# Stage 1's hidden chunk squared by VectorE inside its PSUM bank

## The edit

VectorE's square of stage 1 becomes one scalar_tensor_tensor, max(pre, 0) times `act_out`, that reads the chunk's PSUM bank and writes the result back into it. The low half is then the bank minus `hidden_hi`. `hidden` is no longer used in stage 1. ScalarE's relu into `act_out` waits for the square of two chunks before, instead of for its low half, and VectorE's square has no wait for the low half. TensorE may write a bank again once the low half of the chunk in it is done, instead of once its relu is done; the first two gate chunks of stage 2 wait in the same way. Stage 2's own chunks are as before, under the name `finish2`.

```diff
 # ScalarE, step1
                 if not known(s, 2):
-                    act.wait_ge(hidden_lo_done, s - 1)
+                    act.wait_ge(hidden_done, s - 1)
                 act.activation(act_out[:, f % 2, 0:w], bank[f % BANKS][:, 0:w], ACT.Relu).then_inc(act_done, 1)
 # VectorE
-            def finish(s, f, w, product):
-
+            def finish1(s, f, w):
+
+                pre = bank[f % BANKS][:, 0:w]
                 dve.wait_ge(act_done, s + 1)
-                if not known(s, 2):
-                    dve.wait_ge(hidden_lo_done, s - 1)
-                dve.tensor_tensor(hidden[:, f % 2, 0:w], *product, ALU.mult).then_inc(hidden_done, 1)
+                dve.scalar_tensor_tensor(out=pre, in0=pre, scalar=0.0, in1=act_out[:, f % 2, 0:w],
+                                         op0=ALU.max, op1=ALU.mult).then_inc(hidden_done, 1)
+                dve.wait_ge(hidden_done, s + 1)
+                dve.wait_ge(hidden_hi_done, s + 1)
+                dve.tensor_tensor(hidden_lo[:, f % SLOTS, 0:w], pre, f32(hidden_hi[:, f % SLOTS, 0:w]),
+                                  ALU.subtract).then_inc(hidden_lo_done, 1)
+
+            def finish2(s, f, w):
+
+                dve.wait_ge(act_done, s + 1)
+                dve.wait_ge(hidden_lo_done, s - 1)
+                dve.tensor_tensor(hidden[:, f % 2, 0:w], bank[2 * (f % 2) + 1][:, 0:w], act_out[:, f % 2, 0:w],
+                                  ALU.mult).then_inc(hidden_done, 1)
                 dve.wait_ge(hidden_done, s + 1)
                 dve.wait_ge(hidden_hi_done, s + 1)
                 dve.tensor_tensor(hidden_lo[:, f % SLOTS, 0:w], hidden[:, f % 2, 0:w],
...
 # VectorE, tile1
-                    r = act_out[:, f % 2, 0:w]
-                    finish(F1 * t + f, f, w, (r, r))
+                    finish1(F1 * t + f, f, w)
...
 # VectorE, tile2
-                    finish(s, f, w, (bank[2 * (f % 2) + 1][:, 0:w], act_out[:, f % 2, 0:w]))
+                    finish2(s, f, w)
...
 # TensorE, up1
                 if not known(s, BANKS):
-                    pe.wait_ge(act_done, s - BANKS + 1)
+                    pe.wait_ge(hidden_lo_done, s - BANKS + 1)
 # TensorE, up2
                 if known(t, 1) and f < 2:
-                    pe.wait_ge(act_done, s)
+                    pe.wait_ge(hidden_lo_done, STEPS1 - 2 + 2 * f)
```

## The program it belongs to

```python
# N = 6016 tokens, C = d_model = 256; d_ff is 2048 in stage 1 and 1536 in stage 2
qn = q / (norm(q, axis=1) + 1e-6);  kn = k / (norm(k, axis=1) + 1e-6)
a = softmax(kn.T @ qn / tau)              # 256 x 256
x = (v @ a)                               # 6016 x 256
h = np.maximum(x @ w_in, 0.0)             # stage 1
x = h * h @ w_out
xn = x / sqrt(mean(x * x) + 1e-6) * rms_g # stage 2
g, val = xn @ w_gate, xn @ w_val
out = (g / (1 + exp(-g))) * val @ w_out2
```

## The kernel as it stood

| what | before |
|---|---|
| median of 3 runs | 1169.67 us (1169.61 to 1169.95) |
| profiled execution: its time / its span | 1172.43 us / 1170.6 us |
| PE (matmul) busy | 1154.4 us, 99% |
| DVE (VectorE) busy | 645.8 us, 55% |
| ACT (ScalarE) busy | 531.4 us, 45% |
| POOL (GpSimd) busy | 242.9 us, 21% |
| PE share of the chain that ended last | 95% |
| mean granted TensorE clock | 0.999 |

### Its profile

The page is one execution under the profiler, slowest core; times in us unless marked ns, Lnnn a source line. Parts: engine busy times, 40 slices in busy tenths (PEclk is TensorE's granted clock), DMA queues, the critical chain, the costliest instruction groups (busy, mean ns, idle before and its releaser), DMA issues.

```text
span 1170.6 us, 14452 instructions
## 1 busy us (share of the span) xinstructions
PE 1154.4 (99%) x5166; PEld 965.0 (82%) x5166; DVE 645.8 (55%) x759; ACT 531.4 (45%) x816; POOL 242.9 (21%) x175
## 2 busy tenths in 40 slices
PE   7999999999999999999999999999999999999998
PEld 6888877877888888888988888888888888888888
DVE  5775889879678578577754333333333333333333
ACT  5665554655655655655644333333333333333332
POOL 0100556455144144143222100000000000000000
PEclk9999999999999999999999999999999999999999
DMA  9710021121010010010010200101001010000000
GB/s 352 267 41 1 1 77 35 43 77 31 6 36 17 20 36 15 21 32 14 24 37 1 68 21 17 37 1 36 17 19 36 0 36 11 25 31 0 18 19 14
DMA packets 20239, 46.49 MB, mean 40 GB/s; under 512 B 1760, under 2 KB 3040, under 8 KB 19936
## 3 DMA queue, kind: packets, MB, share of 16 engines
q1 hardware_dynamic: 20192, 45.88, 11.3%
HBM read 33.56 MB, written 12.32 MB: 39 GB/s over the span
## 4 chain that ended last, share of the span: by engine, by line
PE 95%; DVE 2%; ACT 1%; DMA 1%; issue 0%; SPq 0%; DVEq 0%
PE bank L685 18%; PE bank L686 18%; PE bank L687 18%; PE y_psum L685 13%; PE y_psum L686 13%; PE y_psum L687 13%; PE bank L692 3%; DVE hidden L620 1%; DVE hidden_lo L623 1%; DMA qk_raw<-k 1%; ACT act_out L425 0%; PE y_psum L806 0%; PE y_psum L807 0%; ACT hidden_hi L429 0%; DVE wo_hi L639 0%
## 5 line engine op out<-in xcount | busy, mean ns | idle before, releaser
L623 DVE TENSOR_TENSOR hidden_lo<-hidden,hidden_hi 128x512 fp32r<-128x512 f32 (+1 forms) x336 | 270.0, 804 | 119.1 <-ACT hidden_hi L439 110.9
L685 PE MATMUL y_psum<-hidden_hi,wo_hi 128*128 128x512 f32 (+1 forms) x672 | 259.4, 386 | 5.5 <-DVE hidden_lo L623 5.5
L687 PE MATMUL y_psum<-hidden_hi,wo_lo 128*128 128x512 f32 (+1 forms) x672 | 258.5, 385 | 0.0
L686 PE MATMUL y_psum<-hidden_lo,wo_hi 128*128 128x512 f32 (+1 forms) x672 | 258.5, 385 | 0.0
L620 DVE TENSOR_TENSOR hidden<-act_out 128x512 f32<-128x512 f32 (+1 forms) x192 | 182.5, 951 | 117.5 <-ACT act_out L425 117.4
L620 DVE TENSOR_TENSOR hidden<-bank,act_out 128x512 f32<-128x512 f32 (+1 forms) x144 | 97.8, 679 | 264.1 <-PE bank L687 260.0
L425 ACT ACTIVATE act_out<-bank 128x512 f32<-128x512 f32 (+1 forms) x192 | 113.2, 590 | 224.3 <-PE bank L687 210.3
L439 ACT ACTIVATE hidden_hi<-hidden 128x512 fp32r<-128x512 f32 (+1 forms) x144 | 89.7, 623 | 224.8 <-DVE hidden L620 224.8
L306 POOL TENSOR_TENSOR x_lo<-x_raw,x_hi 128x512 fp32r<-128x512 f32 (+1 forms) x48 | 65.0, 1376 | 537.4 <-ACT x_hi L397 530.8
L685 PEld LDWEIGHTS y_psum<-hidden_hi,wo_hi 128*128 128x128 f32 x672 | 126.1, 188 | 32.7 <-DVE hidden_lo L623 8.3
L436 ACT ACTIVATE act_out<-bank 128x512 f32<-128x512 f32 (+1 forms) x144 | 84.9, 589 | 147.9 <-PE bank L687 147.9
(11 more groups left out here) (98 smaller groups left out, 1198.8 us busy)
## 6 DMA issues: line engine op xcount, KB each, us to landing
qk_raw<-q SPq DMA_DIRECT2D x11, 512.0 KB, 6.6
qk_raw<-k SPq DMA_DIRECT2D x11, 512.0 KB, 8.7
x_raw<-vT SPq DMA_DIRECT2D x11, 512.0 KB, 4.6
normalised_x<-y SPq DMA_DIRECT2D x11, 512.0 KB, 3.1
x_raw<-normalised_x SPq DMA_DIRECT2D x11, 512.0 KB, 4.2
outT<-y SPq DMA_DIRECT2D x11, 512.0 KB, 3.1
win_raw<-w_in SPq DMA_DIRECT2D x4, 512.0 KB, 8.4
qk_raw<-w_out SPq DMA_DIRECT2D x2, 1024.0 KB, 11.4
```

The source lines that it names most:

```text
L623: dve.tensor_tensor(hidden_lo[:, f % SLOTS, 0:w], hidden[:, f % 2, 0:w], f32(hidden_hi[:, f % SLOTS, 0:w]), ALU.subtract).then_inc(hidden_ ...
L685: pe.matmul(out, left[0], right[0], start=start, stop=False)
L686: pe.matmul(out, left[0], right[1], start=False, stop=False)
L687: return pe.matmul(out, left[1], right[0], start=False, stop=stop)
```

## Measured

The kernel now needs 0.67% less time.

| | before | after |
|---|---|---|
| median, us (4 runs each) | 1169.81 (1169.61 to 1170.32) | 1162.1 (1162.05 to 1162.4) |
| ratio after/before, 95% interval | | 0.9933 (0.9918 to 0.9948) |
| span of the profiled execution, us | 1170.6 | 1160.2 |
| DVE busy, us | 645.8 | 551.4 |
| POOL busy, us | 242.9 | 209.8 |

The change made the kernel 7.7 us faster. The two profiled spans differ by 10.4 us, but 2.7 us of that lie in the head, which the change does not touch: stage 1's first matmul started at 64.42 us before and at 61.75 us after. From there to the end it is 1106.2 against 1098.5 us, and this difference of 7.7 us is that of the medians.

A forecast was written before the change was run, and what follows sets the result against it. Prediction: TensorE bounds stage 1, so its recorded idle is all that can be won: 1169.7 - 5.5 idle + 0.3 left for weight pieces = 1164.5 us, range 1163.6 to 1167.0; faster 0.88, same 0.08, slower 0.04.

The forecast's parts named there:

- The cause: Stage 1: while GpSimd works, VectorE's SBUF-only square and subtraction took 1.78 and 1.63 us; a PSUM operand would shorten them.
- the ceiling: Stage 1, 118 to 700 us: TensorE's matmuls idled 5.5 us in five places for VectorE's low half; nothing else winnable.
- The rest that was left: Weight pieces' copies and scalings stay in SBUF and stay slow, so 0.3 us of TensorE's idle was left.
- The price of the square: Stage 1's square on VectorE with a PSUM operand: 0.74 us, taken from a scalar_tensor_tensor that reads a bank.
- that of the subtraction: Stage 1's subtraction on VectorE with a PSUM operand: 0.69 us, taken from stage 2's product of the same width.
- The way to the other side: VectorE's in-place bank write might take 2.1 us, making eleven stage 1 tiles slower, about 1209 us; slower 0.04.
- The longer hold on the bank: Stage 1's bank is held until the low half; claimed free, as TensorE has already waited for a later low half.

## Review

### Why the prediction was right in the mechanism and wrong in its size

**The cause, as forecast.** The kernel became 7.7 us faster (1169.8 to 1162.1) because VectorE's square and subtraction in stage 1 no longer have both inputs in SBUF, where they were held up by GpSimd. Before, they took 0.69 us alone and up to 2.34 us beside GpSimd, and TensorE, busy everywhere else in stage 1, had to wait for the result of the subtraction, the low half of the squared chunk. Three measurements show it. With the data back in SBUF and the changed waits kept, the kernel took 1170.57 us beside 1170.53 for the kernel before. With GpSimd's normalisation in the kernel before cut to 64 of 512 columns, and nothing else changed, it took 1162.48 us. And the square stayed at or below 0.700 us with one input in the bank, but reached 2.35 us when only its output lay there. From stage 1's first matmul to the end the profiled executions took 1106.2 us before and 1106.5 with the data back in SBUF, 1098.5 after and 1098.5 with GpSimd's work cut.

**How long the hold-up is.** In the kernel before, at two places (first VectorE, then GpSimd):

```profile
149.23 1.78 DVE L620 TENSOR_TENSOR hidden<-act_out 128x512 f32<-128x512 f32 x1
...
154.44 2.33 DVE L620 TENSOR_TENSOR hidden<-act_out 128x512 f32<-128x512 f32 x1
```

```profile
148.97 3.16 POOL L330 TENSOR_TENSOR y<-y,rinv 128x512 f32<-128x512 f32 x2
...
154.07 2.15 POOL L339 TENSOR_TENSOR wg_lo<-piece_raw,wg_hi 128x768 fp32r<-128x768 f32 x1
```

The square that began at 149.23 did so 0.26 us after GpSimd's pair of products and took 1.78 us. The one from 154.44 ended at 156.77, 0.55 us after GpSimd's subtraction (156.22). The trace of the kernel before shows the same throughout: of the 352 squares and subtractions of 512 columns in stage 1, 104 began while a GpSimd instruction was running. Of these, 102 took over 0.72 us, and each of the 102 ended 0.53 to 0.56 us after the end of a GpSimd instruction; the other 250 took 0.70 us at most. In the kernel after, 108 of 352 began beside a running GpSimd instruction, and none took over 0.70 us. So VectorE was not slowed in proportion: its instruction ended a nearly fixed time after GpSimd's, as if it had stood until then and worked only afterwards. The Trainium skill, "SBUF — State Buffer", section "Who interferes with whom", says that a VectorE instruction with two SBUF inputs contends with a GpSimd instruction that reads SBUF, that whoever issues first has the shared pair for the whole instruction and that the other blocks fully. This case's traces agree, with the 0.53 to 0.56 us above for the VectorE instruction that began second. Where the output lay made no difference here (2353 ns with it in PSUM).

**The step that failed: the ceiling.** The prediction took TensorE's 5.5 us of recorded idle time for all that could be won in stage 1, and forecast 1169.7 - 5.5 + 0.3 = 1164.5 us. That term measured 7.6 us. Recorded idle time understates the loss in three ways. A matmul is recorded as 0.39 us while undisturbed ones start 0.227 us apart, so each of the five recorded gaps hides 0.16 us. The second matmul behind a gap starts 0.11 us late as well. And three places are so short that the matmuls show no idle, though each cost 0.22 to 0.24 us. From start to start the eight places add up: 5.5 recorded, 0.8 hidden, 0.6 at the second matmuls and 0.7 in the short places make 7.6 us. In the kernel before, the weight loads already showed all eight places, with 8.6 us of idle time. The Trainium skill, "Perfetto Trace Analysis", section "Per-instruction lifecycle: what the profiler-reported window actually captures", says that the end time of a TensorE instruction is estimated from its size and a delay of SBUF, not observed. The trace agrees: consecutive matmuls overlap by 0.16 us.

**The rest that was left, 0.3 us, was wrong too.** The prediction kept it for the weight pieces, which VectorE still handles in SBUF. It expected these to stay slow. Of the twelve copies and scalings, seven took 1.64 us or more before and one (1.46 us) after, and TensorE waits nowhere in stage 1 any more. VectorE has slack to spare: with either half of the change alone the waits are gone as well. With the subtraction alone working in SBUF again the kernel took 1163.3 us (1162.3 to 1164.35), with the square's inputs alone back there 1162.3 us; both ratios have intervals that overlap that of the whole change, and both profiled executions took the same 1098.5 us from stage 1's first matmul on.

**What held.** The price of the square, 0.74 us forecast, was 0.70; that of the subtraction was 0.69 as forecast. The way to the other side, a slow write into a bank, did not come: 0.700 us is the longest of 192. The longer hold on the bank, forecast to cost nothing, shows in no wait of TensorE after the change. That reasoning spoke of stage 1's chunks alone: with the data back in SBUF, stage 2's second gate chunk did wait 0.2 us for it.

Not tried: the changed waits with the kernel's first form of the square alone, and the bank as operand with the waits of before. By themselves the new waits won nothing (1170.57 beside 1170.53 us, ratio 0.9988 to 1.0007), and the kernel before gained as much under the old ones once GpSimd's work was cut; whether they matter once the data lie in the bank stays open.

### What to carry to other kernels

When VectorE is at times late and GpSimd works beside it, compare the same instruction with and without an input in PSUM before moving work: an input that already lies in a bank can simply be left there. If VectorE has slack, one of two operations freed may be enough, as it was here. Size a wait of TensorE from start to start against the undisturbed distance of its matmuls, and look at the weight loads too; the idle time of the matmul record was too low here, 5.5 us for 7.6.

### What the runs showed of the hardware

- A square written in place into its PSUM bank by VectorE takes 0.70 us for 128x512, as long as one that goes from SBUF to SBUF undisturbed (0.69 us).
- The hold-up works both ways: GpSimd's product y by rinv had a mean of 1.61 us before and 1.29 us after, and its busy time fell from 242.9 to 209.8 us though none of its instructions was changed.
- Copies and scalings of weight pieces, which have one tensor input and work in SBUF alone, were held up too: a copy of 768 columns took 0.55 us at best and 1.64 us where it began beside a running GpSimd instruction.
- VectorE's reciprocals in stage 1, with one input in SBUF, had a mean of 1745 ns before and 1743 ns after. GpSimd stood still during every one of them, so they do not show whether they would be held up.
